# Scaling of the softmax weights on ScalarE in three of four attentions, with gate and reciprocal multiplied beforehand on VectorE

## The diff under test

For items 0 to 2 (`n < B - 1`) ScalarE scales the weights in place with `coef`, at the step `scale`, once `coefs` tells that the factors are there. VectorE multiplies the reciprocal with the gate on two columns, for all four items. For item 3 VectorE still scales, with one factor in place of two.

```diff
@@ scalar engine
+                elif what == "scale" and n < B - 1:
+                    v, h = args
+                    i, w = 2 * (v % 2) + h, (v // 2 + 1) * P
+                    act.wait_ge(coefs, n * (3 + 3 * UNITS) + 6 + 3 * v)
+                    nc.scalar.activation(a[:, i, 0:w], a[:, i, 0:w], ACT.Copy, scale=coef[:, i:i + 1]
+                                         ).then_inc(weighed, 1)
@@ vector engine, share()
-                made = b * (3 + 2 * UNITS)
+                made = b * (3 + 3 * UNITS)
@@ vector engine
                 elif what == "scale":
                     v, h = args
-                    i, w = 2 * (v % 2) + h, (v // 2 + 1) * P
-                    made = n * (3 + 2 * UNITS) + 3 + 2 * v
+                    i = 2 * (v % 2)
+                    made = n * (3 + 3 * UNITS) + 3 + 3 * v
                     if h == 0:
                         is_out(dve, "score", n, v)
                         ...
                         dve.wait_ge(coefs, made + 1)
                         nc.vector.reciprocal(coef[:, i:i + 2], coef[:, i:i + 2]).then_inc(coefs, 1)
                         dve.wait_ge(coefs, made + 2)
-                    e = 2 * (v % 2) + h
-                    nc.vector.tensor_scalar(a[:, i, 0:w], a[:, i, 0:w], coef[:, i:i + 1], gate[:, v // 2, e:e + 1],
-                                            ALU.mult, ALU.mult).then_inc(weighed, 1)
+                        nc.vector.tensor_tensor(coef[:, i:i + 2], coef[:, i:i + 2], gate[:, v // 2, i:i + 2], ALU.mult
+                                                ).then_inc(coefs, 1)
+                    if n == B - 1:
+                        dve.wait_ge(coefs, made + 3)
+                        nc.vector.tensor_scalar(a[:, i + h, 0:(v // 2 + 1) * P], a[:, i + h, 0:(v // 2 + 1) * P],
+                                                coef[:, i + h:i + h + 1], None, ALU.mult).then_inc(weighed, 1)
```

## The computation

```python
x = _attn_ref(...)            # recurrence over S=768 tokens, B=4, H=8, D=40
x = _moe_ref(x, ...)          # token mixing and a channel MLP, d_model 320
logits = x @ w_gate           # E=4, the best 2 of 4 per token
w = np.exp(sel)
w /= w.sum(-1, keepdims=True) + 1e-09
for e in range(E):
    scores = scale * (q @ k.transpose(0, 2, 1))      # q, k, v: x @ wq[e], ...; Hd=64
    scores = np.where(causal, -1000000000.0, scores)
    scores = scores - scores.max(-1, keepdims=True)
    a = np.exp(scores)
    a /= a.sum(-1, keepdims=True) + 1e-09
    ye = a @ v @ wo[e]
    out += mask * w * ye       # for each of the two chosen
```

## The kernel as it stood

| | before |
|---|---|
| median of 3 runs | 1102.7 us (1095.77 to 1106.22) |
| profiled execution, its time | 1106.74 us |
| its span | 1104.9 us |
| TensorE matmuls busy | 985.4 us (89%) |
| VectorE busy | 575.9 us (52%) |
| ScalarE busy | 362.6 us (33%) |
| GpSimd busy | 265.5 us (24%) |
| mean granted TensorE clock | 0.943 |

### Its profile

The page is one execution under the profiler, slowest core; times in us unless marked ns, Lnnn a source line. Parts: engine busy times, 40 slices in busy tenths (PEclk is TensorE's granted clock), DMA queues, the critical chain, the costliest instruction groups (busy, mean ns, idle before and its releaser), DMA issues. The chain is left out here.

```text
span 1104.9 us, 43331 instructions
## 1 busy us (share of the span) xinstructions
PE 985.4 (89%) x19008; PEld 717.0 (65%) x19008; DVE 575.9 (52%) x1405; ACT 362.6 (33%) x1114; POOL 265.5 (24%) x450
## 2 busy tenths in 40 slices
PE   3877878799999898899999888899999898999977
PEld 3766768466666676666666666666666677555556
DVE  5555565244344797434445788524435775210274
ACT  2233222222112354522212455522112454310165
POOL 4444343122222333112222342212222320000000
PEclk9988686899999899899999999899999999999989
DMA  7233333232421232112121222202111221000000
GB/s 244 68 91 102 89 89 91 58 100 60 123 65 48 70 89 80 54 32 70 43 66 53 72 85 80 75 15 64 47 52 37 53 56 41 22 1 1 0 14 25
DMA packets 61931, 69.71 MB, mean 63 GB/s; under 512 B 33585, under 2 KB 48817, under 8 KB 61745
## 3 DMA queue, kind: packets, MB, share of 16 engines
q1 hardware_dynamic: 61744, 66.94, 21.3%
HBM read 57.47 MB, written 7.86 MB: 59 GB/s over the span
## 5 line engine op out<-in xcount | busy, mean ns | idle before, releaser
L554 POOL TENSOR_TENSOR QI<-QT,masks 128x256 f32<-128x256 f32 x144 | 111.0, 771 | 363.7 <-DVE QT L734 363.6
L734 DVE STREAM_TRANSPOSE QT<-PB 128x256 f32<-128x256 f32 x192 | 83.8, 439 | 106.3 <-PE PB L1046 70.2
L1228 PE MATMUL PB<-uf,W 128*128 128x384 f32 x320 | 113.3, 500 | 0.7 <-issue 0.7
L1260 PE MATMUL PB<-work,W 128*128 128x384 f32 x320 | 109.5, 493 | 0.0
L618 ACT COPY TM<-PB 128x384 f32<-128x384 f32 x96 | 46.0, 479 | 179.5 <-DVE EW L869 90.4
L1005 PE MATMUL PB<-TM,QI 64*64 64x96 f32 x2304 | 89.0, 275 | 16.1 <-POOL QI L554 5.7
L1005 PEld LDWEIGHTS PB<-TM,QI 64*64 64x64 f32 x2304 | 61.3, 147 | 45.5 <-issue 31.2
L1228 PEld LDWEIGHTS PB<-uf,W 128*128 128x128 f32 x320 | 58.5, 191 | 47.1 <-issue 13.5
L571 POOL TENSOR_TENSOR BK<-EA,INV 128x160 f32<-128x160 f32 x96 | 49.5, 537 | 160.0 <-DVE INV L751 160.0
L1260 PEld LDWEIGHTS PB<-work,W 128*128 128x128 f32 x320 | 58.9, 190 | 37.4
L934 DVE TENSOR_SCALAR work<-PB 128x384 f32<-128x384 f32 x40 | 22.3, 557 | 108.2 <-PE PB L1235 54.2
(11 more groups left out here) (148 smaller groups left out, 2026.9 us busy)
## 6 DMA issues: line engine op xcount, KB each, us to landing
EA<-ea_dram SPq DMA_DIRECT2D x48, 498.0 KB, 3.6
LA<-la_dram SPq DMA_DIRECT2D x48, 384.0 KB, 3.4
VT<-vt_dram SPq DMA_DIRECT2D x48, 80.0 KB, 2.3
x_mid_dram<-XO SPq DMA_DIRECT2D x192, 20.0 KB
xs<-x_mid_dram SPq DMA_DIRECT2D x24, 160.0 KB, 3.0
out_dram<-work SPq DMA_DIRECT2D x24, 160.0 KB, 2.6
W<-w_dram SPq DMA_DIRECT2D x7, 320.0 KB, 4.1
QX<-QO SPq DMA_DIRECT2D x96, 16.0 KB, 2.2
```

What stands on the lines that cost most here:

```text
L554: nc.gpsimd.tensor_tensor(gt(QI[j][:]), gt(QT[j][:]), (eye if j == 1 else twice).unsqueeze(1).to_broadcast([P, 4, C]), ALU.add).then_inc(q ...
L734: freed(nc.vector.transpose(ug(QT[j]), pair(ps, 0, TM)[:, :, :, 0:C]), group, i)
L1228: mm = nc.tensor.matmul(b_[:, j, 0:HW], W1[:, f, lo:lo + P], uf[:, f, j * HW:(j + 1) * HW], start=(f == 0 and m % 2 == 0), stop=(f == 1 an ...
L1260: mm = nc.tensor.matmul(b_[:, 0:HW], W2[:, m, f * P:(f + 1) * P], h1[:, m, j * HW:(j + 1) * HW], start=(m == 0), stop=(m == NM - 1), skip_ ...
```

## Expected

TensorE was taken to bound the kernel where the change acts. Minus 5 us from earlier transposes, against plus 3 for copies, 1 to 2 at attention ends and 1 to 2 in the last attention, gave about zero: 1102 us, range 1092 to 1112.

## Timing with the edit

| | before | after |
|---|---|---|
| median of 20 runs | 1101.46 us (1095.45 to 1108.63) | 1108.86 us (1101.3 to 1115.44) |
| profiled execution, its time | 1106.74 us | 1106.60 us |
| its span | 1104.9 us | 1104.8 us |
| TensorE matmuls busy | 985.4 us | 978.5 us |
| VectorE busy | 575.9 us | 548.3 us |

What follows compares the result with a forecast made beforehand.

Steps and rivals of the forecast that it cites:

- what a small operation costs beside the recurrence: 48 two-column multiplies on VectorE: 8 us of its time, 6 of them beside the recurrence, where VectorE still gets about 33 us lighter.
- a longer chain in the last attention alone: In the last attention, 12 multiplies lengthen the chain from sums to weights: plus 1 to 2 us.
- The 12 us of TensorE's idle time in 110 us: First attention beside the recurrence: about 12 us open to any gain, some 36 over three; only VectorE's lateness can be won.
- The gain of the moved scalings: VectorE's transpose, which feeds GpSimd and the next recurrent group, starts earlier: 0.1 to 0.2 us per 36 units, minus 5 us.
- ScalarE's late copies: ScalarE's group copies for the recurrence queue behind two scalings: plus 3 us.
- the strongest slower case: In-order ScalarE blocks at scalings awaiting factors; recurrence copies 0.4 us late in 36 units: 1117 us; slower by over 1%, 0.18.
- ScalarE's added work: ScalarE takes over 72 scalings, estimated at 50 us; its busy share rises from half to nearly two thirds.
- The end of each attention: TensorE has nothing else there; later, slower scalings add 0.6 us or so at each end: plus 1 to 2 us.
- The 12.7 us in 10 places: TensorE's existing waits for the scaling, cited for the attention ends, where TensorE has nothing else to do.

## Review

### Why the prediction was wrong

The change made the kernel slower, 1108.9 us against 1101.5, ratio 1.0055 (1.0036 to 1.0075). The forecast was 1102 us, with gains and costs that cancel. The time lies inside the range of 1092 to 1112 us, but the move is real where none was forecast.

**The main cause is the added multiply of two columns on VectorE, 0.16 us long, in each of 48 units.** With the multiply alone, and every scaling still on VectorE, the kernel took 1.0039 of the time before. With it kept and the addition of 1e-9 taken out, so that the chain was as long as before, the changed kernel took 0.9983. A second multiply gave 1.0111; the kernel before without the addition gave 0.9936. The shares are medians with intervals of 0.2 to 0.45% on either side: that the multiply costs is shown, its exact share of the loss is not.

**The step that failed: what a small operation costs beside the recurrence.** The forecast counted it only as VectorE's busy time, against 39 us taken off, and as a longer chain in the last attention alone, 1 to 2 us. The last attention lost about half a microsecond (55.8 to 56.4 us in the profiles), in part because a scaling with one factor is shorter than one with two (0.48 against 0.60 us for two of 128 columns). The rest of the loss lies in the attentions beside the recurrence. In a narrow unit (0 to 7) VectorE often works without a pause before the recurrence's transpose, and TensorE stands behind that transpose: 1.03 us in unit 3 of item 2, where the multiply made the transpose 0.16 us and TensorE's next group 0.17 us later. In the 16 narrow units that ran at a granted clock of 1.00 in both profiles the multiply alone added 1.9 us in sum, in six wide ones 0.06 us. A two-column multiply put behind the scalings, which makes no weight later, cost 1.0043. So the weights need not be late for a small operation to cost; its place in VectorE's order, ahead of work that TensorE waits for, is enough. The 12 us of TensorE's idle time in 110 us had been read as a ceiling for gains; part of them were such waits, and a wait grows with whatever stands ahead of it.

**The gain of the moved scalings was right in total and wrong in place.** Forecast: 0.1 to 0.2 us in each of 36 units, 5 us. With the multiply and only the narrow units 0 to 7 on ScalarE the kernel took 0.9989, 0.5% (about 5 us, uncertain by about 4) less than with the multiply alone. At a clock of 1.00 in both profiles, 16 narrow units got 4.6 us shorter in sum, by up to 1.3 us each, and some got longer, by up to 0.6 us. In unit 3 of item 2 the transpose starts 1.1 us earlier. In the wide unit from which the forecast had taken its rows the transpose did not start earlier at all, 3.86 us behind the exponential against 3.87, since it waits for TensorE there.

**ScalarE's late copies were about right in total and wrong in place.** Forecast: 3 us, spread over the units, with 1117 us as the strongest slower case, that ScalarE blocks at its scalings. That mechanism is real, but the profile shows it plainly in one wide unit alone. With only units 8 to 11 on ScalarE the kernel took 1.0079, 0.4% (4 us) over the multiply alone; moving units 10 and 11 back to VectorE brought the change from 1.0055 to 1.0009. In item 1 ScalarE waits 1.35 us for the factors of unit 10, scales for 1.76 us, and its copies for the recurrence come behind, so that the unit takes 11.4 us in place of 9.9. The other two units 10 take what they took before (10.98 and 8.97 us), so the direct delay in units 8 to 10 is 1.5 us, and the rest of the 4 us is not traced. ScalarE's time by itself is not shown to cost: the same scalings added on spare data gave 1.0022 (0.9994 to 1.0050). ScalarE's added work was 40 us, where the forecast had 50.

**The end of each attention** was forecast at 1 to 2 us in all. TensorE's gap ahead of the transposes of the last unit grew from 2.12 to 2.62 us in item 0, from nothing to 0.87 in item 1 and from 2.54 to 3.01 in item 2, 1.8 us in sum, which agrees, for its direct part. The 12.7 us in 10 places that the forecast took for waits at these ends were mostly others: 6.9 us lay in the last attention, where VectorE still scales, and 4.7 at the ends. With only unit 11 on ScalarE the kernel took 1.0085, more than its idle time shows, so what that unit costs in full stays open.

**The clock enlarges it.** TensorE's clock has two levels here, 1.2 and 2.4 GHz, and a stretch with a granted clock below 1.00 spent part of its time at the lower one. In unit 9 of item 1 TensorE was idle for 1.80 us both before and with the multiply alone, but the unit took 9.38 us at a clock of 1.00 and 11.01 at 0.85, and such falls come in different units in different kernels. Outside the first 361 to 370 us TensorE was idle and busy, by the sums over the rest of each profile, as follows ("narrow" means units 0 to 7; the units named are those that ScalarE scales):

| kernel | TensorE idle, us | busy, us | median, us |
|---|---|---|---|
| without the addition, narrow units | 49.3 | 678.4 | 1093.6 |
| before, without the addition | 49.7 | 680.5 | 1096.5 |
| the change, without the addition | 51.5 | 682.8 | 1100.1 |
| multiply, narrow units | 53.4 | 676.7 | 1102.0 |
| multiply, units 0 to 9 | 54.6 | 679.3 | 1105.6 |
| before | 55.4 | 679.3 | 1101.5 |
| multiply behind the scalings | 55.6 | 683.7 | 1105.5 |
| added load on ScalarE | 55.8 | 679.7 | 1105.4 |
| multiply alone | 56.3 | 686.2 | 1106.7 |
| the change | 56.4 | 679.5 | 1108.9 |
| multiply, unit 11 | 57.5 | 685.5 | 1109.9 |
| multiply, unit 10 | 58.9 | 683.5 | 1109.3 |
| multiply, units 8 to 11 | 60.5 | 682.6 | 1110.8 |
| two multiplies | 60.9 | 690.2 | 1116.1 |

The medians rise with the idle time in nearly all rows; the kernel before is the plain exception. From the first row to the last the idle time grows by 11.6 us and the median by 22.5. With two multiplies TensorE was also busy for longer with the same matmuls, 690 us against 678, at a lower granted clock in the narrow units (mean 0.89 against 0.95). That the idle time causes the falls of the clock is not shown: the busy time, which the clock sets, doesn't follow it row by row, and a fall that I had tied to one gap of 3.01 us came in another kernel behind a gap of 2.68 and stayed away behind one of 3.01. Nor do the 1.0 us of idle between before and the change account for the 7.4 us between their medians; it is the timed runs that carry the causes above.

The parts add up within their intervals: the multiply 0.39%, the narrow units minus 0.5%, the wide units 0.4%, in sum 0.3%, where 0.55% was measured. The missing quarter of a per cent is within the intervals of these differences, about 0.4% each; whether narrow and wide units also act on each other was not settled.

### What to carry to other kernels

Where an in-order engine serves two chains, price an added operation by what stands behind it in that engine's order, not by its size: 48 multiplies of two columns cost 0.39% here, by the medians more than half of the whole loss, and dropping 48 additions gained 0.64%, at least as much as any moved work. (The sums are at least 1, so that adding 1e-9 changes nothing in float32.) Before a large operation goes to an engine that looks idle, look unit by unit at what it does next and when its operand comes: the narrow units gained 0.5%, the wide ones lost 0.4%, and the average share of busy time showed neither. The version that follows from this, short chain and narrow units only, ran in 1093.6 us, 0.9911 of the kernel before; most of that is the short chain, which alone gave 0.9936.

### What the runs showed of the hardware

- A VectorE operation on two columns mostly takes 0.16 to 0.17 us, but up to 0.69 us (the addition ahead of the reciprocal before) and 0.66 us (the second multiply) where GpSimd is at work in the same moment; the reciprocal stayed at 165 to 168 ns in all 48. Two scalings of 256 columns took 1.15 us beside GpSimd and 0.74 us in the last attention, where GpSimd is idle. The Trainium skill ("Advanced Engine Details and Errata", section "VectorE Performance Modes") notes that VectorE's second SBUF port is shared with GpSimd; the trace agrees in direction, and no run here took GpSimd away to prove it. In the unit with the multiply of 0.66 us the two scalings behind it took 0.62 us, where they took 1.15 before: the delay moved from one operation to the other.
- A scaling with one per-partition factor is some 60 ns shorter than one with two, at every width in the last attention (0.48 against 0.60 us for two scalings of 128 columns, 0.88 against 1.00 for two of 512).
- The Trainium skill ("VectorE: DVE Perf Modes", section "Rules for kernel authors") says of chained VectorE operations to minimise their number. Here one fewer in each of 48 units was worth 0.64%.
